# Split scores for three tiles of block-causal attention, with fixed PSUM banks and earlier value loads

**Profile.** One profiled execution on the slowest core, in us unless ns is written; L12 is line 12 of the kernel. 1 busy time (PEld: TensorE's weight loads), 2 busy tenths in 40 slices (PEclk: granted clock), 3 DMA queues, 4 the chain that ended last, 5 costly groups with the idle time before them and its releaser, 6 DMA issues.

```text
span 953.4 us, 16909 instructions
## 1 busy us (share of the span) xinstructions
PE 936.6 (98%) x6126; PEld 851.6 (89%) x6126; DVE 645.7 (68%) x966; ACT 545.5 (57%) x996; POOL 282.0 (30%) x280
## 2 busy tenths in 40 slices
PE   8999999999999999999999999999999999999997
PEld 5666666589999999999999999998899988999986
DVE  4787888866557475565857648778769768676543
ACT  4566555557644575445865456656567555665433
POOL 0133315634600165001650016550046620254100
PEclk9999999999999999999999999999999999999999
DMA  6365655436221542215322153331262321433022
GB/s 125 94 170 131 150 127 141 107 113 201 69 67 45 177 133 67 68 44 195 115 67 67 45 190 87 100 88 56 65 200 79 89 67 45 133 87 98 17 66 67
DMA packets 157887, 96.58 MB, mean 101 GB/s; under 512 B 65264, under 2 KB 141168, under 8 KB 157808
## 3 DMA queue, kind: packets, MB, share of 16 engines
q1 hardware_dynamic: 156464, 94.96, 34.5%
q10 hardware_dynamic: 1344, 0.56, 0.3%
HBM read 81.27 MB, written 14.22 MB: 100 GB/s over the span
## 4 chain that ended last, share of the span: by engine, by line
PE 82%; DVE 6%; ACT 3%; issue 3%; DMA 3%; SPq 2%; POOL 1%; ACTq 0%; DVEq 0%; POOLq 0%
PE ps L1242 36%; PE ps L1353 19%; PE ps L1365 12%; PE ps L1215 3%; PE ps L1223 3%; PE ps L1209 3%; PE ps L1197 2%; DMA wop<-in_moe_w_in 1%; PE ps L1169 1%; DVE wHL L966 1%; PE ps L1182 1%; PE ps L1232 1%; ACT wHL L639 1%; DVE uHL L1072 1%; SPq L328 1%
## 5 line engine op out<-in xcount | busy, mean ns | idle before, releaser
L1242 PE MATMUL ps<-xt,wHL 128*128 128x384 f32 x1440 | 255.2, 326 | 0.9 <-ACT u L688 0.9
L1242 PEld LDWEIGHTS ps<-xt,wHL 128*128 128x128 f32 x1440 | 237.0, 189 | 1.6 <-ACT u L688 1.5
L1242 PE MATMUL ps<-xb,wHL 128*128 128x384 f32 x1080 | 199.0, 327 | 1.1 <-DVE col L1038 0.7
L490 POOL TENSOR_TENSOR wop<-wop 128x256 f32<-128x256 f32 x60 | 56.1, 936 | 461.8 <-DMA wop<-in_moe_w_val 231.7
L1353 PE MATMUL ps<-uHL,wo 128*128 128x384 f32 x1152 | 189.2, 326 | 0.3 <-DVE uHL L1072 0.2
L1353 PEld LDWEIGHTS ps<-uHL,wo 128*128 128x128 f32 x1152 | 187.2, 189 | 1.4 <-issue 0.9
L1242 PEld LDWEIGHTS ps<-xb,wHL 128*128 128x128 f32 x1080 | 178.6, 189 | 4.7 <-DVE col L1038 4.4
L1072 DVE TENSOR_TENSOR uHL<-u,uHL 128x768 fp32r<-128x768 f32 x84 | 80.7, 960 | 101.0 <-ACT uHL L736 101.0
L736 ACT ACTIVATE uHL<-u 128x768 fp32r<-128x768 f32 x84 | 70.6, 840 | 137.1 <-PE ps L1353 75.0
L1365 PE MATMUL ps<-wo,uHL 128*128 128x512 f32 x648 | 141.7, 380 | 0.4 <-DVE uHL L1072 0.3
L1365 PEld LDWEIGHTS ps<-wo,uHL 128*128 128x128 f32 x648 | 122.0, 189 | 18.7 <-DVE uHL L1072 1.8
(11 more groups left out here) (126 smaller groups left out, 1173.1 us busy)
## 6 DMA issues: line engine op xcount, KB each, us to landing
wo_raw<-in_moe_w_out SPq DMA_DIRECT2D x84, 256.0 KB, 2.7
wop<-in_moe_w_in SPq DMA_DIRECT2D x48, 256.0 KB, 3.2
wop<-in_moe_w_gate SPq DMA_DIRECT2D x36, 256.0 KB, 3.4
wop<-in_moe_w_val SPq DMA_DIRECT2D x36, 256.0 KB, 3.2
xr<-x_scratch SPq DMA_DIRECT2D x12, 384.0 KB, 4.6
x_scratch<-x2sb SPq DMA_DIRECT2D x6, 768.0 KB, 3.3
xr<-x_scratch SPq DMA_DIRECT2D x6, 768.0 KB, 6.7
out_x<-osb SPq DMA_DIRECT2D x17, 256.0 KB, 3.1
```

The lines of the kernel that those rows point to most:

```text
L490: pool.tensor_tensor(w[:, 2], w[:, 5], w[:, 6], ALU.add).then_inc(w_sum, 1)
L1242: mm = pe.matmul(ps[:, bank, 0:N], wHL[n % 2][:, k, b, i * P:(i + 1) * P], alternate(x[:, a, i]), start=start and i == 0 and m == 0, stop= ...
```

**Starting point.**

| what | before |
|---|---|
| time, median of 3 | 956.39 us |
| the profiled execution's own time | 955.15 us |
| its span | 953.4 us |
| TensorE busy | 936.6 us, 98% |
| VectorE, ScalarE, GpSimd busy | 68%, 57%, 30% |
| granted TensorE clock | 0.999, full in all 40 slices |
| TensorE waits from 18 to 210 us | 2.8 us for values (longest 1.5), 1.2 us for x_end, 0.5 us for copies of transposed probabilities |
| MLP matmuls of split operands, busy time over count | 128x512 (L1365): 141.7 us / 648 = 0.22 us; 128x384 (L1242): 255.2 us / 1440 = 0.18 us |

**Task.**

```python
scores = np.matmul(q, k.transpose(0, 1, 3, 2)) / np.sqrt(64)   # q, k, v: (4, 8, 576, 64)
scores = np.where(block_i >= block_j, scores, -1e9)            # blocks of 64 positions
attn = np.exp(scores - scores.max(-1, keepdims=True))
attn = attn / (attn.sum(-1, keepdims=True) + 1e-9)
x = np.matmul(attn, v)                     # -> 2304 tokens x 512
h = x @ w_in;  x = (h * np.tanh(softplus(h))) @ w_out          # 512 -> 2048 -> 512
xn = x / rms(x) * rms_g
out = (silu(xn @ w_gate) * (xn @ w_val)) @ w_out2              # 512 -> 1536 -> 512
```

**Patch.** Outputs of the transposes get fixed banks in place of a rotation; tile 3's first head (`PT3A`) goes through bank 7, which so far held only the outputs. The copy of the last output rows moves from VectorE to ScalarE, and VectorE copies the outputs before it copies the transposes. SyncE loads values ahead of storing a pair. For pairs 1 to 15, the scores of tiles 1, 2 and 3 are taken in three passes over split operands: ScalarE makes the high parts and GpSimd the low parts, both from the copies of qT and kT in SBUF. Tiles 0 and 4, and pair 0, stay as they were.

```diff
+        qHL = [sb(f"qHL{i}", [P, 2, 3 * P], F32R, at=attn) for i in range(2)]
+        kHL = [sb(f"kHL{i}", [P, 2, 4 * P], F32R, at=attn) for i in range(2)]
...
-        (PV4, QUERIES, PT1, PT0_TAILS, KEYS, PT2A_4B, PT4A, PT2B, PT3A, PT3B), USES = range(10), 10
-        def ring(g, use):
-            return 4 + (USES * g + use) % 3
+        PV4, QUERIES, PT1, PT0_TAILS, KEYS, PT2A_4B, PT4A, PT2B, PT3B = (4 + i % 3 for i in range(9))
...
 # SyncE, for each g
                 if g >= 2:
-                    store_pair(g - 2)
                     if g < PAIRS:
                         load_v(g)
+                    store_pair(g - 2)
...
 # GpSimd
+            def split_qk(g):
+                pool.wait_ge(k_high, g)
+                pool.tensor_tensor(kHL[g % 2][:, 1], kT[g % 2][:, 0:512], kHL[g % 2][:, 0].bitcast(F32), ALU.subtract)\
+                    .then_inc(qk_low, 1)
+                pool.wait_ge(q_high, g)
+                pool.tensor_tensor(qHL[g % 2][:, 1], qT[g % 2][:, P:512], qHL[g % 2][:, 0].bitcast(F32), ALU.subtract)\
+                    .then_inc(qk_low, 1)
+
+            split_qk(1)
             for g in range(PAIRS):
+                if g + 2 < PAIRS:
+                    split_qk(g + 2)
                 if g == PAIRS - 1:
                     weight_sums(3)
                 scale_x(g)
                 if g in (2, 3):
                     first_weights(g - 2)
                 if g in (4, 14):
                     weight_sums(1 + g // 14)
                 if g == 6:
                     first_block(0)
                 if g == 9:
                     first_block(1)
                 if g == 10:
                     first_sums()
                 if g in (11, 12):
                     first_operand(12 - g)
...
 # ScalarE
+            def highs(g):
+                act.wait_ge(k_out, g + 1)
+                act.activation(kHL[g % 2][:, 0], kT[g % 2][:, 0:512], ACT.Copy).then_inc(k_high, 1)
+                act.wait_ge(q_out, g + 1)
+                act.activation(qHL[g % 2][:, 0], qT[g % 2][:, P:512], ACT.Copy).then_inc(q_high, 1)
...
                 exp_item(g, 0)
+                if g >= 2:
+                    x_last_out(g - 2)
                 if g + 1 < PAIRS:
                     queries_out(g + 1)
                 exp_item(g, 1)
                 if g + 1 < PAIRS:
                     keys_out(g + 1)
+                    highs(g + 1)
...
 # VectorE
-                if g >= 2:
-                    x_last_out(g - 2)
...
                     row_max(g, 3)
+                if last:
+                    x_out(g - 1)
                 probT24_out(g)
...
                     probT3_out(g)
-                if last:
-                    x_out(g - 1)
...
 # TensorE, in scores(g, i)
                 if i == 0:
                     pe.wait_ge(q_out, g + 1)
                     pe.wait_ge(k_out, g + 1)
+                    need(pe, qk_low, 2 * g)
...
+                    if t and g:
+                        for m, (x, y) in enumerate(PASSES):
+                            for p in range(2):
+                                rows = slice(64 * p, 64 * p + 64)
+                                mm = pe.matmul(ps[:, b + p, c0:c0 + w], qHL[par][rows, x, P * t - P:P * t],
+                                               kHL[par][rows, y, 0:w], start=False, stop=m == 2, skip_group_check=True)
+                        continue
...
                     probT(g, 2, 1, PT2B, 0).then_inc(pt2_ps, 1)
+                    need(pe, x_summed, g)
+                    probT(g, 3, 0, PVB, 0).then_inc(pt3a_ps, 1)
                     pe.wait_ge(pt24_out, g + 1)
-                    probT(g, 3, 0, ring(g, PT3A), 0).then_inc(pt3a_ps, 1)
-                    need(pe, pt4_out, g)
-                    probT(g, 3, 1, ring(g, PT3B), 0).then_inc(pt3b_ps, 1)
+                    probT(g, 3, 1, PT3B, 0).then_inc(pt3b_ps, 1)
```

More of the change, by code:

```diff
@@ L201, in build @@
         PVB = 7
-        (PV4, QUERIES, PT1, PT0_TAILS, KEYS, PT2A_4B, PT4A, PT2B, PT3A, PT3B), USES = range(10), 10
-        def ring(g, use):
-            return 4 + (USES * g + use) % 3
+        PV4, QUERIES, PT1, PT0_TAILS, KEYS, PT2A_4B, PT4A, PT2B, PT3B = (4 + i % 3 for i in range(9))
         def key_bank(g):
-            return ring(g - 1, KEYS) if g else ring(-1, PT1)
+            return KEYS if g else PT1
         inverses = prob4[:, S:S + 8]
@@ L229, in build @@
         k_out = sem("k_out")
+        k_high = sem("k_high")
+        q_high = sem("q_high")
+        qk_low = sem("qk_low")
         scores_ready = sem("scores_ready")
@@ L587, in queries_out @@
                 act.wait_ge(q_ps, g + 1)
-                act.activation(qT[g % 2][:, 0:512], ps[:, ring(g - 1, QUERIES)], ACT.Copy, scale=0.125)\
+                act.activation(qT[g % 2][:, 0:512], ps[:, QUERIES], ACT.Copy, scale=0.125)\
                     .then_inc(q_out, 1)
@@ L596, in blocks, with x_last_out @@
                 return ps[:, bank, 0:P * n].rearrange("p (a b) -> p a b", b=P)
+            def highs(g):
[3 more added lines that the diff above has]
+                act.activation(qHL[g % 2][:, 0], qT[g % 2][:, P:512], ACT.Copy).then_inc(q_high, 1)
+            def x_last_out(g):
+                act.wait_ge(pv_end, g + 1)
+                need(act, x_end_stored[g % 2], 16 * (g // 2))
+                act.activation(x_end[g % 2][:], ps[:, PV4, 0:64], ACT.Copy).then_inc(x_last, 1)
             queries_out(0)
@@ L609, in _ @@
                 act.wait_ge(pt3b_ps, g + 1)
-                act.activation(pT32[:, 1, :, 1], blocks(ring(g, PT3B), 4), ACT.Copy).then_inc(pt3b_out, 1)
+                act.activation(pT32[:, 1, :, 1], blocks(PT3B, 4), ACT.Copy).then_inc(pt3b_out, 1)
+            x_last_out(PAIRS - 2)
             act.wait_ge(pt4_ps, PAIRS)
-            act.activation(pT4[:], blocks(ring(PAIRS, KEYS), 4), ACT.Copy).then_inc(pt4_out, 1)
+            act.activation(pT4[:], blocks(KEYS, 4), ACT.Copy).then_inc(pt4_out, 1)
+            x_last_out(PAIRS - 1)
             def guess_both(q):
@@ L869, in probT1_out @@
                 dve.wait_ge(pt1_ps, g + 1)
-                src = ps[:, ring(g + 1, PT1)].rearrange("p (h a b) -> p h a b", h=2, b=P)
+                src = ps[:, PT1].rearrange("p (h a b) -> p h a b", h=2, b=P)
                 dve.tensor_copy(pT10[:, :, :, 1], src).then_inc(pt1_out, 1)
@@ L879, in probT0_out @@
                     dve.wait_ge(pt24_ps, PAIRS + 1)
-                dve.tensor_copy(pT10[:, :, 0, 0], blocks(ring(g + 1, PT0_TAILS), 2)).then_inc(pt0_out, 1)
+                dve.tensor_copy(pT10[:, :, 0, 0], blocks(PT0_TAILS, 2)).then_inc(pt0_out, 1)
             def probT24_out(g):
@@ L886, in probT24_out @@
                 if g == PAIRS:
-                    dve.tensor_copy(pT4_last, ps[:, ring(g, PT0_TAILS), 2 * P:3 * P]).then_inc(pt24_out, 1)
+                    dve.tensor_copy(pT4_last, ps[:, PT0_TAILS, 2 * P:3 * P]).then_inc(pt24_out, 1)
                     return
                 n = 4 if g else 3
-                dve.tensor_copy(pT32[:, 0, 0:n, 0], blocks(ring(g, PT2A_4B), n)).then_inc(pt24_out, 1)
+                dve.tensor_copy(pT32[:, 0, 0:n, 0], blocks(PT2A_4B, n)).then_inc(pt24_out, 1)
             def probT4_out(g):
                 dve.wait_ge(pt4_ps, g + 1)
-                dve.tensor_copy(pT4[:], blocks(ring(g + 1, PT4A), 4)).then_inc(pt4_out, 1)
+                dve.tensor_copy(pT4[:], blocks(PT4A, 4)).then_inc(pt4_out, 1)
             def probT2_out(g):
                 dve.wait_ge(pt2_ps, g + 1)
-                dve.tensor_copy(pT32[:, 1, 0:3, 0], blocks(ring(g, PT2B), 3)).then_inc(pt2_out, 1)
+                dve.tensor_copy(pT32[:, 1, 0:3, 0], blocks(PT2B, 3)).then_inc(pt2_out, 1)
             def probT3_out(g):
                 dve.wait_ge(pt3a_ps, g + 1)
-                dve.tensor_copy(pT32[:, 0, :, 1], blocks(ring(g, PT3A), 4)).then_inc(pt3a_out, 1)
+                dve.tensor_copy(pT32[:, 0, :, 1], blocks(PVB, 4)).then_inc(pt3a_out, 1)
             def tails_out(g):
                 dve.wait_ge(tail_ps, g + 1)
-                bank = ring(g - 1, PT0_TAILS)
+                bank = PT0_TAILS
                 dve.tensor_scalar(qT[g % 2][:, 512:S], ps[:, bank, 256:320], 0.125, None, ALU.mult)
@@ L914, in x_out @@
                 dve.tensor_copy(x_sum[g % 2][:], ps[:, PVB]).then_inc(x_summed, 1)
[L916 to L920, removed]
             tails_out(0)
@@ L947, in _ @@
                     probT3_out(g)
-                if last:
-                    x_out(g - 1)
-            x_last_out(PAIRS - 1)
             def block_low(s, i):
@@ L1168, in queries @@
                 for t in range(4):
-                    tr = pe.transpose(ps[:, ring(g - 1, QUERIES), P * t:P * t + P], raw_q[g % 2][:, t], ident[:])
+                    tr = pe.transpose(ps[:, QUERIES, P * t:P * t + P], raw_q[g % 2][:, t], ident[:])
                 tr.then_inc(q_ps, 1)
             def tails(g):
-                bank = ring(g - 1, PT0_TAILS)
+                bank = PT0_TAILS
```

(28 more changed lines are left out.)

**After the run.** Change in run time: +2.6%.

| what | before | after |
|---|---|---|
| time, median of 4 runs each | 956.34 us | 980.29 us (978.99 to 981.23) |
| ratio after to before, 95% interval | | 1.0255 (1.0238 to 1.0272) |
| span of the profiled execution | 953.4 us | 979.0 us |
| TensorE busy | 936.6 us | 934.2 us |
| mean granted TensorE clock | 0.999 | 0.983 |

The kernel became 2.5% slower. TensorE's busy time, which counts slow stretches too, fell by 2.4 us, and its idle time in the span grew from 16.8 to 44.8 us. Two parts of the page of the changed kernel, the busy shares of TensorE and the granted clock in 40 slices, show where it lies: in the first quarter, which is attention.

What follows compares the result with a forecast made beforehand. The prediction took TensorE to bound the kernel during attention. From 956.4 us it took 7.5 for split passes and 4.5 for waits, and added 23 for low parts: 967.4 us, predicted as 967.5, 8 times in 10 between 959 and 975.

Steps and rivals of the forecast that it cites:

- scores in three passes: In attention, scores of tiles 3, 2 and 1: about 1.6 to 1.7 us per pair instead of 2.19, saving 7.5 us.
- waits for values, x_end and copies: In attention: TensorE's waits for values, x_end and probability copies, 4.5 us together, should go.
- waits for low parts: Scores wait for GpSimd's low parts behind MLP preparation: about 12 us in pair 12, about 23 us together.
- half clock behind three of these waits: In attention: no row showed what a 12 us gap does to TensorE's clock; a risk upwards, given no size.
- The strongest counter-case: In attention: split saves 15 us, only pair 12 waits, 12 us, giving 949 us; faster by over 0.2% had chance 0.09.

**Why the prediction was right in its direction and wrong in its size.**

**The main cause was forecast, and the runs showed it.** The prediction said that scores would wait for low parts which GpSimd makes behind its one-off preparation of the MLP. The changed kernel's TensorE waits 28.3 us in five pairs for just that, 12.8 us of it in pair 12, where about 12 us were forecast. With only the order in GpSimd's program altered, so that the low parts come first, the wait shrank to 0.2 us and the time fell to 947.35 us, 0.7% below the 954.39 us of the kernel before on the same chip, where the changed kernel had taken 2.5% more than the kernel before. So these waits, and the slow work that follows three of them, are the main cause of the 24 us lost.

**The sum was 11 us, and 24 us were measured.** By the spans (25.6 us), the terms compare so:

| term | forecast | found in the traces |
|---|---|---|
| scores in three passes | -7.5 | about -5.3 (0.35 us x 15 pairs) |
| transposes at the end of a pair | none | about -6.0 (0.40 us x 15) |
| waits for values, x_end and copies | -4.5 | -4.5 |
| waits for low parts | +23 | +28.3 |
| half clock behind three of these waits | named as a risk, not in the sum | +8.9 |
| end of attention and start of the MLP | none | +4.3 |
| sum | +11 | +25.7 |

- **The step that failed is the clock.** The prediction saw full clock in all slices and left the price of a gap out of the sum, as a risk upwards. With it the sum would have been about 976 us; the waits, taken 5.3 us too short, bring most of the rest. In the trace the price is 3.1, 3.0 and 2.8 us: the chain from the first mask matmul of the scores to the last value products takes 6.89, 6.79 and 6.61 us behind the waits of pairs 5, 9 and 12, and 3.80 us in an ordinary pair. Keeping TensorE busy with transposes that nothing uses in these three gaps brought back full speed behind them (0.78 us for tile 3 in place of 1.44), and 5.0 us in all, mostly because the wait of pair 14 grew by 1.5 us and lost the clock in its turn, for another 2.2 us. The Trainium skill describes such gaps ("TensorE: Matmul & The Clock Gate", HAM oscillation — how this bites in real kernels): a wait for a load lets the engine go cold, and the next work starts at the lower rate. The trace agrees, with a wait for GpSimd in the place of a load: the granted clock is 0.50 in the 6 us behind pair 12's wait.
- **The waits were mis-sized where gains came first.** For pair 5 about 2.5 us were forecast and 6.0 us measured. The preparation ended when it had before (65.66 us, before 65.24), but the scores were due at 62.0 us and no longer at 65.4 us, since the pairs ahead had become 0.75 us shorter each. The forecast took TensorE's dates from the kernel before, and a faster TensorE waits longer for an engine that keeps its dates. In pair 12 the forecast held because both dates moved: the load of the second x block hangs on TensorE's own transposes of pair 11, and the block ended 8.6 us later than before while the scores were due 8.0 us later.
- **The saving per pair was larger than forecast, for another reason.** Three passes took 1.80 us for tiles 3, 2 and 1 and not the 1.6 to 1.7 of the forecast; of 0.39 us saved, 0.35 are left in the length of a pair, where 0.5 were forecast. The Trainium skill counts four passes for true float32 ("FP8 and Floating Point Precision", TensorE Precision Notes); by that count three of four would be an estimated 0.71 us for tile 3, and the trace has 0.77. The other 0.40 of the 0.75 us came from the rest of the change, which the prediction gave no such gain: with float32 scores put back and the fixed banks kept, a pair lasts 11.14 us in place of 11.54, and the kernel took 950.78 us, 0.4% less than before. The trace points to the banks: bank 7, which so far held only outputs, takes one group of transposes. In the kernel before, TensorE sat idle 0.9 us in four places from 80 to 105 us, ahead of such transposes, until VectorE's copies were out; in the changed kernel's trace (80 to 103 us) none of this is left. No run put the banks alone back.
- **The waits for values and x_end did go, but it seems that this was partly because TensorE stood still.** With the low parts made first, 2.6 us of waits for values came back, and with float32 scores 1.0 us, beside 1.5 us for x_end.
- **The end was not looked at.** In the last pair VectorE now copies outputs before the transposes, and ScalarE copies the last output rows before it turns to the MLP. Two new waits stand there, of 1.0 us for VectorE and 0.8 us for ScalarE; they are in all three altered kernels too, and no run put these copies back. From the MLP's fifth product (at 221.42 us, before at 200.12) to the end it takes 757.6 us in the changed kernel and 753.3 us before. Of these 4.3 us, 2.1 lie in that ending. Beyond it, the MLP's matmuls wait 3.2 us for VectorE in place of 0.7; why they do was not tested.

The strongest counter-case, that the split saves 15 us and only pair 12 waits, fell on both counts: the split saved about 5.3 us, 11.3 with the transposes, and five pairs waited.

**What to carry to other kernels.**

Work that the bottleneck needs in every round must not stand behind one-off work in an in-order queue, even where the engine is only 30% busy: what counts is the longest stretch that it is held, its own waits for loads included, 12.44 us here. When dates are carried over from the old trace, move those of the engine that gets faster, and follow each date of the slower one back to what it hangs on: the first weights kept theirs, and the second x block, whose load hangs on TensorE, moved with TensorE. The difference is the wait. And price a long TensorE wait at its length plus the slow work behind it, 2.2 to 3.1 us here behind the four longest.

**What the runs showed of the hardware.**

- Of the waits for low parts, those of 4.9 us (pair 14 with the gaps filled), 5.2, 6.0 and 12.8 us were followed by work at half speed, and those of 3.5 and 0.9 us (pairs 14 and 15 of the changed kernel) by work at full speed, 0.78 to 0.79 us for tile 3. The slow work cost 2.2, 3.0, 3.1 and 2.8 us more than at full clock, so the longest wait did not cost the most behind it.
- Two heads' three-pass products overlap in the two halves of the rows: six matmuls of 512 columns end in 0.77 us, where six after one another would take an estimated 1.3 us by the MLP's 0.22 us for one.
- With the low parts made first, SyncE's issuing comes to the fore in places: from 91.8 to 100.8 us the chain lies for 6.7 us on SyncE's queue, at 0.4 to 0.6 us for most transfers, and for 1.8 us on the way of row sums into DRAM. All in all TensorE waits 2.6 us for values there, from 18 to 180 us.
